# Scores, routing and masking reordered in the attention stage, 39 unread products in the routing tail, and the last down products ordered by output tile

**Trace summary.** How to read it: one execution, slowest core, us unless ns; L and a number is a source line. 1 busy time by engine, 2 the same in 40 slices (tenths; PEclk the granted TensorE clock), 3 DMA queues, 4 the chain that set the end, 5 groups by cost and what they waited for, 6 DMA issues and landing times.

```text
span 556.8 us, 8851 instructions
## 1 busy us (share of the span) xinstructions
PE 507.2 (91%) x3089; PEld 437.2 (79%) x3089; DVE 286.2 (51%) x518; ACT 271.1 (49%) x425; POOL 134.0 (24%) x126
## 2 busy tenths in 40 slices
PE   4877775599999999999979999999999999999992
PEld 4665664499999999999968888888888888888881
DVE  2445455678868868877883234363333363343111
ACT  2434454565676676766763344363435354443210
POOL 1223331211011011012852122233212125222212
PEclk9889896599999999999999999999999999999997
DMA  8889611256557467476555312244242226000001
GB/s 302 284 266 314 197 58 40 88 214 265 197 217 264 165 250 264 151 264 236 113 189 211 121 78 75 98 127 152 75 151 75 75 80 221 0 0 0 0 0 75
DMA packets 21010, 82.86 MB, mean 149 GB/s; under 512 B 6912, under 2 KB 7168, under 8 KB 13824
## 3 DMA queue, kind: packets, MB, share of 16 engines
q1 hardware_dynamic: 17248, 70.54, 36.4%
q0 software_dynamic: 3168, 7.89, 3.7%
q10 hardware_dynamic: 576, 4.19, 2.2%
HBM read 76.25 MB, written 6.36 MB: 148 GB/s over the span
## 4 chain that ended last, share of the span: by engine, by line
PE 82%; POOL 4%; DVE 4%; issue 4%; DMA 3%; SPq 1%; ACT 1%; POOLq 0%; ACTq 0%
PE ps L314 45%; PE ps L334 16%; PE ps L336 8%; POOL records L466 3%; PE ps L947 2%; DVE relu L683 2%; PE ps L938 2%; PE ps L930 2%; DMA y_sorted<-tiles_in 1%; PE ps L972 1%; PE ps L1031 1%; PE ps L955 1%; PE ps L966 1%; DMA x_all<-x_rows 1%; DMA slot_rows<-x_all,row_block 1%
## 5 line engine op out<-in xcount | busy, mean ns | idle before, releaser
L314 PE MATMUL ps<-w_hi,h_split 128*128 128x512 f32 x384 | 125.3, 390 | 1.1 <-DVE h_split L886 1.1
L667 DVE TENSOR_TENSOR w_lo<-stage,w_hi 128x2048 fp32r<-128x2048 f32 x46 | 104.6, 2290 | 38.3 <-ACT w_hi L527 38.3
L314 PE MATMUL ps<-x_split,w_hi 128*128 128x512 f32 x384 | 118.4, 389 | 2.0 <-DVE x_split L872 2.0
L527 ACT ACTIVATE w_hi<-stage 128x2048 fp32r<-128x2048 f32 x54 | 102.2, 1909 | 13.3 <-PE ps L314 13.3
L886 DVE TENSOR_TENSOR h_split<-square,h_split 128x512 fp32r<-128x512 f32 x48 | 35.4, 743 | 134.7 <-POOL square L479 134.7
L479 POOL TENSOR_TENSOR square<-relu 128x512 f32<-128x512 f32 x48 | 57.9, 1210 | 176.6 <-ACT relu L633 175.9
L633 ACT ACTIVATE relu<-ps 128x512 f32<-128x512 f32 x48 | 28.7, 598 | 132.0 <-PE ps L314 132.0
L334 PE MATMUL ps<-x_split,w_hi 128*128 128x464 f32 x256 | 85.5, 387 | 1.3 <-DVE x_split L795 1.3
L314 PEld LDWEIGHTS ps<-x_split,w_hi 128*128 128x128 f32 x384 | 72.0, 188 | 17.3 <-DVE x_split L872 2.3
L314 PEld LDWEIGHTS ps<-w_hi,h_split 128*128 128x128 f32 x384 | 72.1, 188 | 16.7 <-issue 1.9
L334 PE MATMUL ps<-h_split,w_hi 128*128 128x464 f32 x256 | 83.9, 380 | 0.0
(11 more groups left out here) (122 smaller groups left out, 524.0 us busy)
## 6 DMA issues: line engine op xcount, KB each, us to landing
stage<-slabs SPq DMA_DIRECT2D x52, 1024.0 KB, 4.8
y_sorted<-tiles_in SPq DMA_DIRECT2D x22, 512.0 KB, 7.3
stage<-slabs ACTq DMA_DIRECT2D x4, 1024.0 KB, 8.7
x_all<-x_rows SPq DMA_DIRECT2D x12, 256.0 KB, 4.3
cst<-consts SPq DMA_DIRECT2D x1, 561.0 KB, 5.7
y_sorted<-tiles_in SPq DMA_DIRECT2D x2, 256.0 KB, 4.8
slot_rows<-x_all,row_block POOLq DMA_INDIRECT x18, 4.5
row_next<-slot_token SPq DMA_DIRECT2D x16, 0.5 KB, 2.4
```

The source lines that it names most:

```text
L314: done = nc.tensor.matmul(out_ap, w[a], x[b], start=first and n == 0, stop=last and n == 2)
L527: return nc.scalar.activation(w_hi[:, j, :], stage[:, j, :], ACT.Copy)
L667: nc.vector.tensor_tensor(w_lo[:, j, :], stage[:, j, :], w_hi[:, j, :].bitcast(F32), ALU.subtract).then_inc(split_done, 1)
```

**Old kernel.**

| | us or share |
|---|---|
| time, median of 3 runs | 553.89 (553.81 to 558.65) |
| the profiled execution's own time | 558.65 |
| its span | 556.8 |
| PE busy | 507.2 (91%) |
| DVE, ACT, POOL busy | 286.2, 271.1, 134.0 |
| scores of tile 2, of tile 11 begin (chain of waits) | 18.45, 83.25 |
| first expert product begins | 106.27 |
| the chain's last products end | 544.48 |
| mean granted clock of PE | 0.962 |

**Reference program.**

```python
# B=2, H=8, S=768, D=64; N=B*S=1536 tokens of 512; E=8 experts
for t in range(S):                        # decayed linear attention
    state = gamma * state + k[t] (x) v[t]
    y[t] = scale * q[t] @ state
x = y as [1536, 512]
logits = x @ w_gate                       # top-1 expert, with capacity N//E*2
h = relu(x_of_expert @ w1[e])             # 512 -> 1024
out[i] = prob[i] * (h @ w2[e])            # 1024 -> 512, 0 where over capacity
h = relu(out @ w_in)                      # 512 -> 2048
result = (h * h) @ w_out                  # 2048 -> 512
```

**Modification.**

- Constants are reordered so that the first, small transfer also has the scales of q; the first tile's v and k go separately; tile 1's k and q are loaded ahead of the rest of the constants; ACT scales q after the small transfer alone.
- ACT copies the routed rows before it scales the next q. DVE makes `hot` for tile t-1 at the end of step t, where it made it after the mask of step t+1.
- PE makes 3, 5, 2, 24 and 5 products of 128x128 by 128x512 (39 in all) between the steps of the routing tail; nobody reads them.
- In the last layers the products of slices 14 and 15 are made tile by tile of the output, where they were made slice by slice.

```diff
@@ -45,7 +45,7 @@
 def constant_layout(B, H, S, D):
 
     C, NP = S // P, H // 2
-    sizes = [("krdec", C * H), ("causal", P), ("odec", NP * P), ("sdec", C * NP), ("ident", P), ("before", P),
+    sizes = [("krdec", C * H), ("sdec", C * NP), ("causal", P), ("odec", NP * P), ("ident", P), ("before", P),
              ("iota_e", H), ("select", H), ("token", B * C), ("pair", 2 * B * C),
              ("iota_s", 2 * P), ("iota_i", NPLAN), ("full", MORE)]
     at, place = 0, {}
@@ -241,6 +241,7 @@
         q_scaled = sem("q_scaled")
         kq_landed = [sem(f"kq_landed{i}") for i in range(3)]
         kv_landed = [sem(f"kv_landed{i}") for i in range(3)]
+        first_k_landed = sem("first_k_landed")
         v_scaled = sem("v_scaled")
         scores_ready = sem("scores_ready")
         masked = sem("masked")
@@ -352,13 +353,15 @@
 
             load_kq(0)
             sp.dma_start(cst[:, 0:first], consts[:, 0:first]).then_inc(causal_landed, 16)
-            load_kv(0)
+            sp.dma_start(v_rows[0], tiles_in[0:P, 3 * BANK:4 * BANK]).then_inc(kv_landed[0], 16)
+            sp.dma_start(k_rows[0], tiles_in[0:P, 2 * BANK:3 * BANK]).then_inc(first_k_landed, 16)
+            load_kq(1)
             sp.dma_start(cst[:, first:], consts[:, first:]).then_inc(const_landed, 16)
             sp.dma_start(wg[:, :, :].rearrange("p k e -> p (k e)"), w_gate).then_inc(const_landed, 16)
             sp.dma_start(cap_i[:, :], capacity).then_inc(const_landed, 16)
-            for t in (1, 2):
-                load_kq(t)
-                load_kv(t)
+            load_kv(1)
+            load_kq(2)
+            load_kv(2)
             sp.wait_ge(const_ready, 1)
             sp.dma_start(slot_token.rearrange("(p r) o -> p (r o)", p=P), zero_i[:, :]).then_inc(table_zero, 16)
             for t in range(NT):
@@ -495,7 +498,7 @@
             def scale_q(t):
 
                 act.wait_ge(*landed(kq_landed, t))
-                act.wait_ge(const_landed, 48)
+                act.wait_ge(causal_landed, 16)
                 if t >= 2:
                     act.wait_ge(y_ready, t - 1)
                 for r in range(NP):
@@ -529,17 +532,20 @@
             def clear(lo, hi):
                 nc.scalar.memzero(y_sorted[:, lo * BANK:hi * BANK]).then_inc(y_cleared, 1)
 
+            act.wait_ge(ones_ready, 1)
+            nc.scalar.activation(parts[:, 0:1], ones[:, 0:1], ACT.Copy)
             scale_q(1)
+            act.wait_ge(const_landed, 48)
             nc.scalar.activation(before[:, :], const("before"), ACT.Copy).then_inc(before_ready, 1)
             for t in range(NT):
                 if chunk(t):
                     copy_state(t)
                 if 2 <= t < 6:
                     load_slab(t - 2)
+                if t:
+                    copy_rows(t - 1)
                 if t and t + 1 < NT and chunk(t + 1):
                     scale_q(t + 1)
-                if t:
-                    copy_rows(t - 1)
                 if 6 <= t < 10:
 
                     j, half = (t - 6) // 2, slice(t % 2 * SLAB // 2, (t % 2 + 1) * SLAB // 2)
@@ -724,16 +730,14 @@
                     nc.vector.tensor_copy(token_i[:, :], const("token"))
                     nc.vector.tensor_copy(pair[:, :, :].rearrange("p t a -> p (t a)"), const("pair"))
                     nc.vector.tensor_scalar(picked[:, :], const("iota_e"), float(N // P), None, ALU.mult)
-                if t >= 2:
-                    hot_slots(t - 2)
                 if t:
                     choose(t - 1)
+                if 7 <= t < 11:
+                    split_first(t - 7)
                 keep_y(t)
                 if t:
                     rank_tile(t - 1)
-                if 7 <= t < 11:
-                    split_first(t - 7)
-            hot_slots(NT - 2)
+                    hot_slots(t - 1)
             choose(NT - 1)
             rank_tile(NT - 1)
             hot_slots(NT - 1)
@@ -951,6 +955,8 @@
 
             def add_state(t):
 
+                if t == 0:
+                    pe.wait_ge(first_k_landed, 16)
                 for r, hp, lo, hi in heads():
                     done = nc.tensor.matmul(ps_state[lo:hi, r, :], k_rows[t % 3][:, r * P + lo:r * P + hi],
                                             v_dec[t % 2][:, r * P + lo:r * P + hi],
@@ -1013,10 +1019,19 @@
                     rank_rows(t - 1)
                 if chunk(t) < C - 1:
                     add_state(t)
+            def spin(n):
+
+                for _ in range(n):
+                    nc.tensor.matmul(ps[:, 0, :], w_hi[:, 0, 0:P], w_hi[:, 0, 0:BANK], start=True, stop=True)
+
+            pe.wait_ge(split_done, 1)
+            spin(3)
             route(NT - 1)
             first_rows(NT - 2)
             logits(NT - 1)
+            spin(5)
             rank_rows(NT - 1)
+            spin(2)
             first_rows(NT - 1).then_inc(first_ready, 1)
             pe.wait_ge(picked_summed, NT)
             nc.tensor.matmul(ps_count, ones[:, :], picked[:, :], start=True, stop=True).then_inc(count_ready, 1)
@@ -1031,7 +1046,9 @@
                         done = nc.tensor.transpose(ps_xt[:, r, k, :], slot_rows[:, r, k * P:(k + 1) * P], ident)
                     done.then_inc(xt_ready, 1)
 
+            spin(24)
             transpose_slots(1)
+            spin(5)
             pe.wait_ge(plan_ready, 1)
             nb = pe.value_load(n_blocks[0:1, 0:1], min_val=E, max_val=NPLAN - 1)
             with pe.Fori(0, nb) as i:
@@ -1089,17 +1106,31 @@
                             pe.wait_ge(acc_out[t], g + 1)
                         tt = slice(t * P, (t + 1) * P)
                         done = passes(ps_acc[t], (h_hi[:, f % 4, tt], h_lo[:, f % 4, tt]),
-                                      (w_hi[:, slot_w, w], w_lo[:, slot_w, w]), f == 0, f == FT - 1)
-                        if f == FT - 1 and t < TT - 1:
-                            done.then_inc(acc_ready, 1)
+                                      (w_hi[:, slot_w, w], w_lo[:, slot_w, w]), f == 0, False)
                     done.then_inc(f_down_done, 1)
 
+                def down_tiles():
+
+                    for t in range(TT):
+                        for f in (FT - 2, FT - 1):
+                            if t == 0:
+                                pe.wait_ge(f_h_ready, g * FT + f + 2)
+                            slot_w = (f // 4 * 2 + 1) % RING
+                            w = slice((f % 4) * BANK, (f % 4 + 1) * BANK)
+                            tt = slice(t * P, (t + 1) * P)
+                            done = passes(ps_acc[t], (h_hi[:, f % 4, tt], h_lo[:, f % 4, tt]),
+                                          (w_hi[:, slot_w, w], w_lo[:, slot_w, w]), False, f == FT - 1)
+                            if t == TT - 1:
+                                done.then_inc(f_down_done, 1)
+                            elif f == FT - 1:
+                                done.then_inc(acc_ready, 1)
+
                 LAG = 2
-                for f in range(FT + LAG):
-                    if f < FT:
-                        up(f)
+                for f in range(FT):
+                    up(f)
                     if f >= LAG:
                         down(f - LAG)
+                down_tiles()
 
 
 # ---- launch: numpy lays the arrays out; one core ----
```

**After the run.** Faster: a run takes 3.5% less time than it did.

The changed kernel took 536.82 us (median of 4 runs, 535.39 to 538.79) against 556.27 us for the kernel before in the same comparison (553.81 to 559.15): a ratio of 0.9651, 95% interval 0.9582 to 0.9720, 19.5 us less. The kernel before scatters by 5 us here and by 8 us over the 13 runs of a later comparison (552.42 to 560.60), and its profiled run (558.65 us) is one of its longer ones, while the profiled run of the changed kernel (535.39 us, span 533.4) is its shortest. The two traces therefore differ by 23.4 us of span, 4 us more than the medians; what the traces show per stage is read with that in mind.

The account below looks back on a forecast made before the run. It took attention to be bound by a chain through PE and DVE. Attention 16, clock dips 2, transfer stall -2, routing tail 2.5 and end 1.5 sum to 20 us less: 534 us, range 528 to 542.

Parts of the forecast that it names:

- The steady step: Attention, tile 2 to tile 11: hot rows ready a step earlier take 1.8 us out of each of nine steps, 16 us.
- What the transfers take back: Attention: transfers, already 95% busy at 322 GB/s in one step, have weights competing with tiles; 2 us of stall.
- Clock dips of the attention: Attention: three steps partly at half clock took some 8.4 us, not 6.9; a denser PE perhaps saves 2 us.
- A step left out: Attention: the prediction counted the 1.8 us saving in only nine steps, from tile 2 to tile 11.
- The start: Start of the kernel: reordered loads about neutral, q of tile 1 sooner, constants that routing needs later.
- The routing tail: Routing tail: unread products hold the clock up; 2.6 us at the first expert products, 0.5 us of transposes, less 0.6 us.
- term of 0.6 us for products that outlast a wait: Routing tail: unread products that run longer than PE's wait cost 0.6 us.
- The end: Last layers: output tiles finished 1.3 us apart let the last scatter issue 2 us sooner, less 0.5 us for late slices.

**Why the prediction was right, and where it was not.**

The main cause is that DVE no longer makes the hot rows between the mask and PE's next products. With that one edit undone the kernel took 549.05 us, 12.2 us more than the 536.82 us of the changed kernel, and PE again waited 16.7 us for those rows. That is 12.2 of about 19 us, and 4.4 of the 12.2 need a second edit too, ACT's copy ahead of its scaling, which the forecast left out. The forecast of 534 us, 20 us less (range 528 to 542), came close to the measured 536.82 us, 19.5 us less, but with terms that were off in opposite ways, so the closeness is in part luck.

- **The steady step.** I said that 1.8 us would go out of each step. Nearly right: 6.86 us became 5.14 us, 1.7 us less. But I gave the whole of it to the hot rows, and this is the step of the mechanism that failed. With only the hot rows moved the step was 5.65 us and the time 547.91 us, 7.8 us less than the kernel before; with ACT's copy of the routed rows put ahead of the scaling of q as well it was 5.14 us and 543.47 us, 12.2 us less. The prediction had no term for ACT's order: PE waited 5.4 us for that copy with only the hot rows moved, and 0.6 us in the kernel before. This order was not run by itself. Both that 0.6 us and the balance of the other edits say that alone it would gain little: the changed kernel without the hot rows' move took 549.05 us, 6.7 us under the kernel before, and the unread products (3.1 us by the medians), the start and the end (3.8 us by the traces) come to 6.9 us.
- **What the transfers take back.** I counted 2 us of stall. The changed kernel lost about 4 us there: one step took 8.65 us, with the transfers 100% busy at 336 GB/s from 16 to 51 us (87% and 283 GB/s in the kernel before), PE 2.7 us without v, and the clock at a mean of 0.66 from 41.50 to 45.60 us. With half of the weights loaded later the stretch from the scores of tile 2 to those of tile 11 took 45.97 us in place of 50.09 and that step 4.66 us. This is the term that was mis-sized. I read one window at 95% as nearly full and did not compare the bytes that a shorter attention needs with the rate.
- **Clock dips of the attention.** I gave 2 us for the steps that ran partly at half clock, 8.3 to 8.4 us in place of 6.9. The changed kernel has one such stretch, around the stall, where the kernel before had three, 1.5 us each and 4.5 us in all. The traces alone support this; the kernel before varies from 552.42 to 560.60 us, and its trace came from a long run. Net of all three points, tile 2 to tile 11 took 14.7 us less in that pair of traces, near my 16 us. Without the dips and without the stall (60.3 us in the kernel before against the 45.97 us with the weights later) the steps gave 14.3 us where I had 16, the dips 4.5 us where I had 2, and the stall took 4.1 us where I had 2. Against the changed kernel with the hot rows put back, which had a single step of 8.38 us, the stretch was 11.8 us shorter.
- **A step left out.** I counted nine steps; the one of tile 11 itself also fell, from 8.17 to 5.34 us. About 1.1 us of that is the clock, whose mean was 0.79 in this step before: with the hot rows put back the step took 7.06 us.
- **The start.** I called it neutral; this was wrong. The scores of tile 2 began at 18.38 us before and 16.30 us after, and at 17.70 and 18.44 us in two more traces with the old start, at 15.65 to 17.27 us in four more with the new one. Before, ACT waited until 9.74 us for all the constants, then loaded its function table for 1.28 us and scaled q from 11.04 us; after, q of tile 1 is scaled at 9.13 us, as it lands. The loads' order and the weaker wait are what is left to bring this; neither was run alone. The early copy that pulls the table load forward hardly does: without it the table was loaded at 5.39 us and q scaled at 9.08 us.
- **The routing tail.** I gave 2.5 us net. Without the 39 unread products the kernel took 539.92 us, 3.1 us more with ranges that overlap (1.9 us by the traces). They cost nothing while PE waits for the gathered rows: the first transposes began 10.56 us after the routing of tile 11 with them and 10.77 us without. They give back 2.4 us through the clock: without them the granted clock was 0.50, PE's lower level of 1.2 GHz, for 5.5 us after the first expert product. The term of 0.6 us for products that outlast a wait was about right: the last five ran at half clock from 84.66 us, and the first expert product began at 86.94 us though its split inputs were ready at 86.19, 0.75 us. The Trainium skill ("TensorE: Matmul & The Clock Gate", Part 1: The HAM clock gate) says that activity is what releases a throttle which is there by default. By that rule the unread products should hold the clock in the tail, and the trace agrees until 82.95 us, with 1.00 from 77.00 us on against 0.50 without them; by 84 us it was at 0.50 all the same.
- **The end.** I gave 1.5 us. From the last product to the end it was 10.97 us before and 9.27 us after, 10.98 and 11.03 us in two more traces with the old order and 9.22 to 9.27 us in four more with the tile-by-tile order: 1.7 us.

The sum came out because 16 us for the attention was 4 us too much (12.2 us by the medians with and without the hot rows' move) and the start was 2 us too little. The measured parts, 12.2, 3.1, 2.1 and 1.7 us, come to 19.1 us. The base of 553.89 us was also about 2 us under what more runs of the kernel before gave (555.72).

What stays open: why the start and the transfer-bound stretch vary by up to 5 us between runs of kernels that are equal there; and what DVE's splitting of the first weights (`split_first`), which the diff also moves ahead in four steps, does alone. The sum above leaves it little.

**What to carry to other kernels.**

When an in-order engine makes a small result behind a long one, and another engine needs only the small one, make it at the end of the step before; then look at once at the next engine's order, as here PE waited 0.6 us for ACT's copy before that edit, and moving the copy was worth 4.4 us after it. A shorter step moves the same bytes in less time: add up the bytes that each step needs and move loads with slack out of the jam, but not on top of the writes that the next stage waits for. Filling a wait with work that nobody reads paid here because the stage behind it is bound by PE's clock, and 39 products brought 2 to 3 of 19 us.

**What the runs showed of the hardware.**

- The granted clock fell around two short idle stretches of PE. In the changed kernel PE stood from 80.87 to 82.29 us, made 0.66 us of transposes at 1.00 and stood again until 83.90 us, and then the clock was at 0.50.
- A write of 256 KB to DRAM, in the kernel with half of the weights later, took 4.04 us alone and 10.75 us in a stretch where 1.02 MB of weight loads and 0.60 MB on the queue of the write itself moved.
- ACT's first table load took 1.28 us and the function behind it began 0.02 us later (11.02 and 11.04 us in the kernel before). The Trainium skill ("ScalarE: Activation LUTs", What ACT_TABLE_LOAD costs) has about 1283 ns for the load, and the trace agrees with that. It adds about 1380 ns of drain for every switch to a different set; behind this first load the trace shows no such gap.
